# First-tile order: merged-weight blocks between the first step's products, root ahead of roundings, ScalarE gates one block of eight steps

## The diff under test

- W1's blocks are made in another order (all of the first group of four steps first): four before step 0, four between step 0's products, in other PSUM banks; blocks 6 and 7 reuse banks. `win` moves to the SBUF area of the g buffers, and is laid out by quarters.
- The root stands ahead of two roundings of x on ScalarE; the guard against zero goes from a VectorE instruction (max) into the bias of Sqrt. One more chunk of scores stands ahead of the column sums; the rest of the second half's scores stand ahead of the first turn.
- The second half of v has its own first buffer (`v_first`) and is loaded ahead of w_in.
- In the first eight steps C22's activation is made by ScalarE (Relu, then Square) in place of VectorE's one instruction.
- Weight splits move between steps, and in the first eight steps most low parts stand behind the C22 sum.

```diff
-W1_BLOCKS = ((0, 0, 0, A11), (0, 0, 1, S4), (1, 0, 0, A11), (1, 0, 1, S4),
-             (0, 1, 0, A12), (0, 1, 1, A22), (1, 1, 0, A12), (1, 1, 1, A22))
+W1_BLOCKS = ((0, 0, 0, A11), (0, 0, 1, S4), (0, 1, 0, A12), (0, 1, 1, A22),
+             (1, 0, 0, A11), (1, 0, 1, S4), (1, 1, 0, A12), (1, 1, 1, A22))
...
+W1_EARLY = 4
...
-        win = at("win", 56 * K, [CB, F], F32)
+        win = at("win", 144 * K, [F // WQ, CB, WQ], F32)
+        v_first = at("v_first", 140 * K, [TILE // SQ * CB, SQ], F32)
...
+        tiny = col[:, 48:49]
...
-        w1_banks = (h_a[0], h_a[1], h_b, h_d, acc[0][:, 0, :], acc[0][:, 1, :], acc[1][:, 0, :], acc[1][:, 1, :])
+        w1_banks = (h_a[1], h_b, acc[0][:, 0, :], acc[0][:, 1, :], acc[1][:, 0, :], acc[1][:, 1, :], h_a[1], acc[0][:, 0, :])
...
+        v_first_loaded = sem("v_first_loaded")
...
+        c22_cut = sem("c22_cut")
...
+        def cut_by_scalar(n):
...
+            return n < STEPS
...
         def ws_at(n):
...
-            first = {0: (1, 2), 1: (3,), 2: (4, 5), 3: (6, 7)}
+            first = {0: (1,), 1: (2, 3), 3: (4, 5, 6), 4: (7,)}
...
         def wo_at(n):
...
-            first = (0, 1) if n == 0 else (n + 1,) if n + 1 < STEPS else ()
+            first = (n,) if n < STEPS else ()
...
             def load_v(pair, t):
-                wait(sp, v_turned, 2 * CB * pair + CB * t)
...
+                dst, loaded = (v_first, v_first_loaded) if (pair, t) == (0, 1) else (v_raw, v_loaded)
+                if pair > 0:
+                    wait(sp, v_turned, 2 * CB * pair + CB * t)
...
-                    sp.dma_start(v_raw[g * SQ:(g + 1) * SQ, 0:js * CB, :], src[g]).then_inc(v_loaded, 16)
+                    sp.dma_start(dst[g * SQ:(g + 1) * SQ, 0:js * CB, :], src[g]).then_inc(loaded, 16)
...
+            load_v(0, 1)
...
-                sp.dma_start(win[:, b, :], moe_w_in[b * P:(b + 1) * P, :]).then_inc(win_loaded, 16)
-            load_v(0, 1)
+                sp.dma_start(win[:, :, b, :], moe_w_in[b * P:(b + 1) * P, :].rearrange("p (q c) -> p q c", c=WQ))\
+                    .then_inc(win_loaded, 16)
...
-                    for i in range(2, STEPS):
+                    for i in range(2, STEPS - 2):
...
+                if run == 0:
+                    for i in range(STEPS - 2, STEPS):
+                        load_wo(i)
...
-            pool.wait_ge(consts_ready, 3)
+            pool.memset(tiny, 1e-30).then_inc(consts_ready, 1)
+            pool.wait_ge(consts_ready, 4)
...
+                if n == 1:
+                    pe.wait_ge(w1_copied, 7)
...
-                    w1_block(6)
+                    w1_block(4)
...
-                    w1_block(7)
+                    w1_block(5)
...
+                else:
+                    w1_block(6)
+                    w1_block(7)
...
             def w1_block(i):
...
-                cols = slice((2 * h + g) * WQ, (2 * h + g + 1) * WQ)
+                if i >= 6:
+                    pe.wait_ge(w1_copied, (1, 3)[i - 6])
...
-                    mm = pe.matmul(w1_banks[i], a_t[:, b, m * P:(m + 1) * P], win[:, b, cols], start=(b == 0), stop=(b == CB - 1))
+                    mm = pe.matmul(w1_banks[i], a_t[:, b, m * P:(m + 1) * P], win[:, 2 * h + g, b, :],
+                                   start=(b == 0), stop=(b == CB - 1))
...
-                    pe.wait_ge(consts_ready, 4)
+                    pe.wait_ge(consts_ready, 5)
...
+            scores(late + 1, 0)
...
-            for i in range(late + 1, CHUNKS):
+            for i in range(late + 2, CHUNKS):
...
-            for i in range(late, CHUNKS - SHORT):
+            for i in range(late, CHUNKS):
...
-            for i in range(CHUNKS - SHORT, CHUNKS):
-                scores(i, 1)
...
-            w1_block(1)
-            w1_block(2)
...
-            for i in range(3, 6):
+            for i in range(1, W1_EARLY):
...
-            pe.wait_ge(w1_copied, 4)
+            pe.wait_ge(w1_copied, 2)
...
-                    sc.wait_ge(w1_copied, (1, 5)[i])
+                    sc.wait_ge(w1_copied, (1, 3)[i])
...
             def x_high(run, i):
...
-                    sc.wait_ge(consts_ready, 4)
+                    sc.wait_ge(consts_ready, 5)
...
-                    if i == 0:
-                        sc.wait_ge(w1_ready, 8)
...
+            def cut_c22(n):
...
+                c = cb[:, C22, 0:width(n // STEPS)]
+                sc.wait_ge(sum_done[C22], n + 1)
+                sc.activation(c, c, ACT.Relu).then_inc(c22_cut, 1)
+                sc.wait_ge(c22_cut, n + 1)
+                sc.activation(c, c, ACT.Square).then_inc(g_done[C22], 1)
...
             def g_high(n, blk):
...
+                if blk == C22 and cut_by_scalar(n):
+                    cut_c22(n)
+                if n == 0 and blk == C22:
+                    sc.wait_ge(w1_ready, 8)
...
+                x_high(0, 6)
+                w1_copy(4)
...
+                copy(0, 0, m6_done, sum_done[C12], u2, 0, u2_done)
+                w1_copy(5)
+                for i in ws_at(0):
+                    ws_high(i)
+                copy(0, 0, m7_done, sum_done[C22], u3, 1, u3_done)
...
-                copy(0, 0, m6_done, sum_done[C12], u2, 0, u2_done)
...
-                copy(0, 0, m7_done, sum_done[C22], u3, 1, u3_done)
-                for i in ws_at(0)[:1]:
-                    ws_high(i)
-                for i in wo_at(0)[:1]:
+                for i in wo_at(0):
...
-                for i in ws_at(0)[1:]:
-                    ws_high(i)
-                for i in wo_at(0)[1:]:
-                    wo_high(i)
...
             def step(run, j):
...
+            sc.wait_ge(consts_ready, 5)
+            sc.wait_ge(cols_ready, 2)
+            sc.activation(root, cols_ps[:, 0:4], ACT.Sqrt, bias=tiny).then_inc(root_ready, 1)
...
-            sc.wait_ge(cols_ready, 2)
-            sc.activation(root, cols_ps[:, 0:4], ACT.Sqrt).then_inc(root_ready, 1)
...
+            a_copy(1)
...
-            a_copy(1)
+            w1_copy(2)
+            w0_high(1)
...
-            w1_copy(2)
+            w1_copy(3)
...
-            x_high(0, 6)
-            w1_copy(3)
-            w1_copy(4)
-            w0_high(1)
-            w1_copy(5)
...
             def turn_v(pair, t, b):
...
-                ve.wait_ge(v_loaded, G * 16 * (2 * pair + t + 1))
+                src = v_raw
+                if (pair, t) == (0, 1):
+                    src = v_first
+                    ve.wait_ge(v_first_loaded, G * 16)
+                else:
+                    ve.wait_ge(v_loaded, G * 16 * (2 * pair + t + (pair == 0)))
...
-                ve.transpose(by_squares(xf[:, X_SLOT[t][b], 0:w]), v_raw[:, b:w // SQ * CB:CB, :]).then_inc(v_turned, 1)
+                ve.transpose(by_squares(xf[:, X_SLOT[t][b], 0:w]), src[:, b:w // SQ * CB:CB, :]).then_inc(v_turned, 1)
...
             def middle(run, j):
...
-                if n == 1:
+                if n == 2:
+                    ve.wait_ge(w1_copied, 8)
...
-                for i in ws_at(n):
+                for i in ws_at(n)[:1] if n < STEPS else ws_at(n):
...
-                for i in wo_at(n):
-                    wo_low(i)
+                if n >= STEPS:
+                    for i in wo_at(n):
+                        wo_low(i)
...
             def first_step():
-                ve.wait_ge(w1_copied, 6)
+                ve.wait_ge(w1_copied, W1_EARLY)
...
+                w0_low(3)
...
-                w0_low(3)
+                x_low(0, 6, x_hi_done, x_split)
...
-                for i in ws_at(0)[:1]:
+                for i in ws_at(0):
...
-                for i in wo_at(0)[:1]:
+                sum_of(0, C22)
+                for i in wo_at(0):
...
-                sum_of(0, C22)
-                gate(0, C22)
...
-                for i in ws_at(0)[1:]:
-                    ws_low(i)
-                for i in wo_at(0)[1:]:
-                    wo_low(i)
...
             def step(run, j):
...
-                gate(n, C22)
+                if not cut_by_scalar(n):
+                    gate(n, C22)
+                if n < STEPS:
+                    for i in ws_at(n)[1:]:
+                        ws_low(i)
+                    for i in wo_at(n):
+                        wo_low(i)
...
-            link(ve.tensor_scalar(root, root, 1e-30, None, ALU.max))
...
-            for i in range(2):
-                x_low(0, i, x_hi_done, x_split)
+            x_low(0, 0, x_hi_done, x_split)
...
             def largest(m):
...
+            x_low(0, 1, x_hi_done, x_split)
...
-            for i in range(2, PROD):
+            for i in range(2, 5):
...
+            x_low(0, 5, x_hi_done, x_split)
...
```

## What the kernel has to compute

```python
# attention over the channels: a is 256 x 256
qn = q / (norm(q, axis=1) + 1e-6);  kn = k / (norm(k, axis=1) + 1e-6)
s = kn.T @ qn / tau;  a = softmax(s);  x = v @ a
# first layer
h = x @ w_in;   x = (s * relu(h)**2 + b) @ w_out
# second layer
h = x @ w_in2;  out = (max(h, 0) + alpha * min(h, 0)) @ w_out2
```

## Where the time went without the edit

| | us |
|---|---|
| median of 3 runs | 1057.13 |
| lowest, highest | 1054.7, 1058.84 |
| the profiled execution, its own time | 1057.93 |
| its span | 1056.1 |
| TensorE busy (98% of the span) | 1034.6 |
| VectorE busy (81%) | 852.1 |
| ScalarE busy (58%) | 608.9 |
| chain that ended last: share of TensorE, of VectorE, of ScalarE | 85%, 7%, 3% |

### Profiler output for the unedited kernel

How to read it: one execution, slowest core, us unless ns; L and a number is a source line. 1 busy time by engine, 2 the same in 40 slices (tenths; PEclk the granted TensorE clock), 3 DMA queues, 4 the chain that set the end, 5 groups by cost and what they waited for, 6 DMA issues and landing times.

```text
span 1056.1 us, 13258 instructions
## 1 busy us (share of the span) xinstructions
PE 1034.6 (98%) x4575; PEld 861.5 (82%) x4575; DVE 852.1 (81%) x1284; ACT 608.9 (58%) x1019; POOL 59.1 (6%) x84
## 2 busy tenths in 40 slices
PE   9889999999999999999999999999999999999997
PEld 7757888888888888888898878888888888888996
DVE  6768898798798888888988988777777877877875
ACT  5455667567566566656676666445455455544552
POOL 1002200000000000001453000000000000000000
PEclk9898999999999999999999999999999999999999
DMA  9811110410410420310561424204204203200202
GB/s 351 256 31 30 40 21 14 146 20 1 159 21 1 146 32 1 140 18 11 200 195 35 170 92 141 40 1 140 40 1 140 40 1 110 53 1 0 41 0 36
DMA packets 130371, 77.03 MB, mean 73 GB/s; under 512 B 101616, under 2 KB 107776, under 8 KB 130048
## 3 DMA queue, kind: packets, MB, share of 16 engines
q1 hardware_dynamic: 126944, 71.75, 22.9%
q0 software_dynamic: 1536, 4.20, 1.3%
q10 hardware_dynamic: 1824, 0.23, 0.1%
HBM read 48.44 MB, written 27.72 MB: 72 GB/s over the span
## 4 chain that ended last, share of the span: by engine, by line
PE 85%; DVE 7%; ACT 3%; issue 2%; DMA 2%; SPq 0%; DVEq 0%; ACTq 0%
PE acc L428 15%; PE acc L430 15%; PE acc L429 15%; PE hab L428 7%; PE hab L430 7%; PE hab L429 7%; PE hcd L428 5%; PE hcd L430 5%; PE hcd L429 5%; DMA qk_raw<-in_k_dram 2%; PE acc L512 2%; DVE cb L879 1%; DVE cb L891 1%; DVE g_lo L897 1%; DVE cb L876 1%
## 5 line engine op out<-in xcount | busy, mean ns | idle before, releaser
L678 ACT ACTIVATE g_hi<-cb 128x512 fp32r<-128x512 f32 (+1 forms) x384 | 233.8, 620 | 239.9 <-DVE cb L891 132.5
L428 PE MATMUL acc<-g_hi,wo_hi 128*128 128x512 f32 (+1 forms) x768 | 296.5, 386 | 0.3 <-DVE g_lo L897 0.3
L429 PE MATMUL acc<-g_lo,wo_hi 128*128 128x512 f32 (+1 forms) x768 | 296.2, 386 | 0.0
L430 PE MATMUL acc<-g_hi,wo_lo 128*128 128x512 f32 (+1 forms) x768 | 296.2, 386 | 0.0
L897 DVE TENSOR_TENSOR g_lo<-cb,g_hi 128x512 fp32r<-128x512 f32 (+1 forms) x384 | 246.0, 682 | 53.2 <-ACT g_hi L678 52.3
L428 PEld LDWEIGHTS acc<-g_hi,wo_hi 128*128 128x128 f32 x768 | 144.6, 188 | 27.6 <-DVE g_lo L897 0.6
L429 PEld LDWEIGHTS acc<-g_lo,wo_hi 128*128 128x128 f32 x768 | 144.5, 188 | 27.1
L430 PEld LDWEIGHTS acc<-g_hi,wo_lo 128*128 128x128 f32 x768 | 144.3, 188 | 27.1
L891 DVE SCALAR_TENSOR_TENSOR cb<-cb,alph 128x512 f32<-128x512 f32 (+1 forms) x192 | 142.1, 740 | 18.7 <-ACT cb L660 12.6
L428 PE MATMUL hab<-x_hi,ws_hi 128*128 128x512 f32 (+1 forms) x384 | 150.4, 392 | 1.5 <-ACT u L660 1.1
L429 PE MATMUL hab<-x_lo,ws_hi 128*128 128x512 f32 (+1 forms) x384 | 148.5, 387 | 0.0
(11 more groups left out here) (114 smaller groups left out, 960.9 us busy)
## 6 DMA issues: line engine op xcount, KB each, us to landing
x_dram<-x_hi SPq DMA_DIRECT2D x35, 256.0 KB, 2.6
x_dram<-x_lo SPq DMA_DIRECT2D x35, 256.0 KB, 2.8
x_hi<-x_dram SPq DMA_DIRECT2D x35, 256.0 KB, 5.0
x_lo<-x_dram SPq DMA_DIRECT2D x35, 256.0 KB, 5.2
v_raw<-in_v_dram SPq DMA_DIRECT2D x40, 128.0 KB, 3.3
out_dram<-y_sq SPq DMA_DIRECT2D x40, 128.0 KB, 2.8
qk_raw<-in_q_dram SPq DMA_DIRECT2D x9, 512.0 KB, 11.2
qk_raw<-in_k_dram SPq DMA_DIRECT2D x9, 512.0 KB, 14.0
```

Of the source, the lines that this page charges most:

```text
L428: pe.matmul(dst, w_hi, m_hi, start=start, stop=False, skip_group_check=True)
L429: pe.matmul(dst, w_hi, m_lo, start=False, stop=False, skip_group_check=True)
L430: return pe.matmul(dst, w_lo, m_hi, start=False, stop=stop, skip_group_check=True)
L678: sc.activation(g_hi[:, blk, 0:w], cb[:, blk, 0:w], ACT.Copy).then_inc(g_hi_done[blk], 1)
```

## On the chip

Change in run time: -0.53%.

The changed kernel takes 1050.75 us (median of 4 runs, 1050.04 to 1051.17); the kernel before, run beside it and earlier, 1056.59 us (4 runs, 1054.70 to 1058.84). The ratio is 0.9947, 95% interval [0.9928, 0.9967]: 5.8 us faster, where 10.0 were forecast. The profiled execution took 1051.17 us, span 1049.3.

A forecast was written before the change was run, and what follows sets the result against it. The prediction took TensorE, busy for 98% of the span, as the bound, with gains possible only before about 105 us; 1.3 + 3.1 + 4.4 + 1.2 = 10.0 us off 1057.1 gave 1047.1 us, range 1043.0 to 1052.5.

The forecast's parts named there:

- rival D: A wait in steps 1 to 4 lasts 1-3 us longer: 1048-1050 us, with a dip 1052; chance 0.14.
- part 4: Steps 2 to 7: step 2 falls from 11.41 to 10.20 us, gain 1.2 us, the rest nothing.
- Part 1: Up to block 0 of the merged weights: start at 54.3 against 55.59 us, gain 1.3 us.
- rival B: Clock holds over the column sums or falls later: block 0 up to 2 us earlier, 1045.1 us; chance 0.1.
- The bare copy: The turn's copy to SBUF ahead of block 0, no longer hidden by score instructions: 0.45 us.
- Part 2: Block 0 to step 1: 20.2 us against 23.27, gain 3.1 us.
- Rival A: Clock falls in step 0 or 1: work at half speed costs 2.9 us, 1050.0 us; chance 0.15.
- Part 3: Step 1: 11.0 us against 15.42, gain 4.4 us.
- signs of being wrong: TensorE waits for s1's copy in steps 2 to 7, clock falls at 64-90 us, or block 0 awaits input.
- rival C: ScalarE becomes the bound of the first eight steps: 1057.9 us, with a clock fall 1060.8 us; chance 0.06.
- The 0.8 us behind step 2's merge of four: Step 2: the new merge (2.6 us) ends 0.8 us before S4 needs C22's sum.
- The 0.5 us at step 4's first projection: Step 3: two low parts and wo_low end 0.5 us before the next C11 projection.

The follow-up runs named there:

- the first trace: The kernel before, unedited, as profiled for the prediction: the profiled execution took 1057.93 us.
- the second: Second trace of the kernel before, no edit: 1055.84 us (11 runs), ratio 0.9989; block 0 at 53.40 us.
- The start alone: The kernel before with only the edits ahead of block 0: 1053.64 us (12 runs), ratio 0.9977.
- no filling: Filling: four matmuls into an unused bank ahead of the column sums, added to the fastest kernel (1046.14 us): 1046.66 us, ratio 0.9903.

## Afterwards

### Why the prediction was right and where it was not

The direction was right, and the measured time is inside the stated range, but outside the forecast's own part of it (1045.5 to 1049) and at the edge of rival D's. The mechanism of parts 1 to 3 was right in the main. The size was 10.0 us against 5.8, and most of what is missing is the 2.9 us of steps 3 to 6 in part 4.

**Part 1 (1.3 us).** Against the first trace 2.95 us, against the second 0.76. That the forecast lies between them is luck. The start alone measured 2.7 us over 12 runs, but about half of what its profile is ahead arises behind block 0, where the clock held. The forecast held the column sums at 43.48 and the clock's fall at its length; both vary by execution. From column sums to block 0 it takes 12.11 and 11.12 us before, 10.13 after with a fall of 3.4 us, and 9.24 where the clock holds (the start alone). So rival B, at 0.1, is what happens in part of the executions: the clock held in five of the ten profiles with the early chunk and no filling. The bound wasn't TensorE alone either: with the root late the diagonal product waits 1.69 us and not 0.55, so ScalarE's order counts. The wait ahead of the sums was 0.98 us and not 2.2, since the scores ahead ended later and the fold earlier. The bare copy was sized at 0.45 and is 0.56. Order on SP: block 0 waits for the copy of a (0.56 us) in every profile with the new start, never for w_in, as forecast.

**Part 2 (3.1 us).** 2.9 us: 20.39 us from block 0 to step 1, forecast 20.2. The idle is 0.31 us ahead of A12 and 0.72 ahead of S2 (0.16 before), forecast 1.0; S4 no longer waits. Right. One reading in it is not: "2.9 us are the half clock". The edge is at 76.3, TensorE works again from 77.42, and step 1 starts at 78.86, so only 1.4 us of work ran at half clock in this stretch, 0.7 us lost; the rest of that fall belongs to step 1. The sum goes by the milestones and doesn't use it. Rival A didn't occur in any of the nine profiles of the changed order. But its premise, that 2.2 us of idle bring a fall, holds only in part: of ten such waits ahead of S4, in five profiles with the old order of blocks, six drew one.

**Part 3 (4.4 us).** 3.95 and 3.64 us against the two traces: 11.47 us for step 1, forecast 11.0 (though 10.20 and 0.65 of idle are 10.85). The wait for s1's copy is there, 0.78 us for 0.65, and the experiment with VectorE's gates takes it away (10.26): the place and the reason were right.

**Part 4 (1.2 us, "the rest nothing").** This is the step that failed. Step 2 took 10.75 us and not 10.20, steps 3 to 6 lost 2.92 us that were put at nothing. I had compared C22's longer route (Relu, Square) with the time to C22's projection, "some 4 us of cover". But VectorE's queue is in order: its C22 low part stands ahead of C12's sum and gate, C11's sum and gate and three low parts. While VectorE waits there (1.43 us for 0.70), what it saved on the gate (0.69) is idle again, and everything behind is late: C11's gate, with it u2 and u3 on ScalarE, and the next C22 sum. s1 is late by ScalarE's own queue, where the copy stands behind C22's and C21's Relu and Square: S2 comes 0.2 us late in steps 3 and 5. That is one of the forecast's signs of being wrong, if a small one. All this is rival D and a part of rival C, at 0.14 and 0.06.

Two covers of part 4 were gone too. The 0.8 us behind step 2's merge of four: GpSimd's additions fall on the gate and the low parts before it and take 0.9 us, and S4 comes 0.36 us late. The 0.5 us at step 4's first projection: it waits 0.36 us (0.6 with its start-up), since u3's copy was forecast 0.9 us later than before and is 2.3 us later from the start of its step, behind the late u2 and three roundings. That GpSimd's additions, which come with each slice of w_out, would meet VectorE's work at all, the forecast hadn't seen; each stretches an instruction there by up to 0.54 us.

The runs separate the causes in part: moving the gates alone saves 1.4 us, moving GpSimd alone nothing, spreading the splits alone nothing, all of it together, with merge and wo_low moved as well, 4.6. These queues aren't full: VectorE is busy for 57.4 of the 65.9 us of steps 1 to 6 (87%), and ScalarE for 47.9. It is the order in them, with covers of under 1 us, that lets the next wait eat what one relief alone gives.

### What to carry to other kernels

Judge a longer route not by the deadline of its result but by what is queued behind the instruction that waits for it: moving an operation off a busy engine frees nothing if that engine then stands and waits for it, and pays (1.2 us for three steps here) only with other work put into the wait. Where several queues have under 1 us of slack, a single edit can only move the wait (spreading the splits, moving GpSimd); change the load and the order together, and compare step by step. Take a second trace of the kernel before when the forecast rests on a few microseconds of its start: here 2.2 us of it were of the one execution.

### What the runs showed of the hardware

GpSimd and VectorE hold each other up, and which of the two pays goes by which started first. GpSimd's additions (128 x 256) take 0.74 us by themselves (the median in the kernel before). A low part of VectorE that starts while one runs takes 1.23 us for 0.69; so do merges (1.23 and 1.11) and weight low parts (1.60 for 1.08). Where VectorE's instruction started first, it keeps its time and the addition takes 1.0 to 1.3 us in the changed kernel: the gate at 99.08 takes 0.69 and the addition from 99.12 on (the second of the two at 97.75, both shown above) 1.25; the gate at 87.71, for which the addition had started at 87.49, takes 1.07. In the kernel before, a low part at 125.02 keeps its 0.69 us, and the addition from 125.06 on takes 1.24.

```profile
87.49 1.89 POOL L420 TENSOR_TENSOR wsum<-wsum,wo_raw 128x256 f32<-128x256 f32 x2 [8.49 <-DMA wo_raw<-in_moe_w_out_dram]
...
87.71 1.07 DVE L920 SCALAR_TENSOR_TENSOR cb<-cb 128x512 f32<-128x512 f32 x1
```

All of these read two operands from SBUF. The sums, which read one from PSUM, stay at 0.68 us also where an addition runs beside them for their whole length (77.00, 98.36 and 131.09 us). The Trainium skill (GPSIMD Engine Reference, Specifications) says that GpSimd's SBUF interfaces are shared with VectorE, with contention for VectorE instructions with two SBUF inputs; the traces agree.

The same wait does not always bring the half clock. TensorE stood for 2.2 us ahead of S4 twice in each of five profiles; the granted clock fell at six of these ten waits. At the start, with the early chunk and nothing filled in, it held after an idle of 0.35, 0.51, 0.76, 0.95 and 1.06 us ahead of the column sums and fell after 0.98, 1.15, 1.42, 1.42 and 1.44. Nor is the length of a half-clock stretch the kernel's: the same kernel had 6.8 us of it at its start in one execution and 3.4 us in another. A stretch of 3.4 us there costs 0.9 to 1.0 us on the way from column sums to block 0 (10.11 to 10.26 against 9.25).
